# Attention with routing into an expert layer: a rebuilt beginning and a reordered tail of the first stage

### Which function is being tuned?

```python
# attention: B, H, S, D = 2, 8, 768, 64, in blocks; lam is one number for each head
intra = einsum('bhic,bhjc->bhij', qb, kb) * Dmask          # Dmask[i, j] = lam ** (i - j) for i >= j
out   = einsum('bhij,bhjd->bhid', intra, vb) + einsum('bhid,bhde->bhie', qb * lam_pow, kv_state)
kv_state = lam_block * kv_state + einsum('bhsd,bhse->bhde', kb * rev_pow, vb)
# experts: x is the attention's output, 2 x 768 rows of 512
for b in range(B):
    prev_e = -1
    for s in range(S):
        fresh_e = argmax(x[b, s] @ w_gate)
        e = fresh_e if s == 0 or sigmoid(x[b, s] @ w_local) < 0.5 or prev_e < 0 else prev_e
        prev_e = e
        out[b, s] = softmax(x[b, s] @ w_gate)[e] * (relu(x[b, s] @ w1[e]) @ w2[e])
# then: sigmoid(causal depthwise conv, 5 taps) * (x @ w_val), times w_out
```

### Which lines change?

The first half rebuilds the beginning. Router weights and convolution weights are loaded on the same queue as q, k and v, behind tile 1 and tile 3, and ScalarE copies the router weights into place. The zeros for clearing shrink from 2,048 to 512 columns, read repeatedly. VectorE makes the scores' decay table first and puts the decay of q and the routing constants behind the masks of tiles 0 and 1; tile 1's scores get two banks of PSUM of their own. The second half reorders the tail: the slot numbers that `hot_slots` compares against are copied to PSUM, the choice of the last pair is made in two parts, tile 10 apart from tile 11, GpSimd scatters tile 6 one tile earlier and splits one half of weights later, and TensorE routes pair 4 before the last rows, has more warming there, and transposes the last choice before `late_rows` instead of after the first of them. `n_over` is read by TensorE and ScalarE after the first expert and no longer after the last.

```diff
@@ ScalarE's queue: loads
-            act.dma_start(w_x[:, :, P:P + E + 1], w_router).then_inc(router_in, 16)
-            act.dma_start(conv_c[:, :, :], conv_t).then_inc(conv_in, 16)
             act.wait_ge(ident_ok, 2)
-            nc.scalar.activation(w_x[:, :, 0:P], ident..., ACT.Copy).then_inc(w_x_ok, 1)
+            nc.scalar.activation(w_x[:, :, 0:P], ident..., ACT.Copy)
+            act.wait_ge(router_in, 16)
+            nc.scalar.activation(w_x[:, :, P:P + E + 1], router_sb[:, :, :], ACT.Copy).then_inc(w_x_ok, 2)
@@ SyncE's queue: loads
             load_tile(1)
+            sp.dma_start(router_sb[:, :, :], w_router).then_inc(router_in, 16)
             load_tile(2)
             load_tile(3)
+            sp.dma_start(conv_c[:, :, :], conv_t).then_inc(conv_in, 16)
@@ GpSimd
             for t in range(TILES - 1):
                 scale_qk(t + 1, (t + 1) % RING, (t + 1) % 2)
-                if t >= 4:
+                if 4 <= t < TILES - 2:
                     scatter(t - 4)
+                if t == TILES - 3:
+                    scatter(t - 3)
                 if t == TILES - 2:
                     scatter(t - 3)
                     low_late(TILES - 4)
                     low_late(TILES - 3)
-                half = {6: 0, 8: 1, 9: 2, 10: 3}.get(t)
+                half = {6: 0, 8: 1, 9: 2}.get(t)
                 if half is not None:
                     split_lo_half(half // 2, half % 2)
-            pool.wait_ge(slot_hot_ok, 1)
             low_late(TILES - 2)
             low_late(TILES - 1)
+            split_lo_half(1, 1)
@@ VectorE
+        def score_bank(t, s):
+            return bank[2 + s] if t == 1 else ps_scores[s]
...
+            mask(0)
+            mask(1)
+            add_state(0)
+            query_decay()
+            sum_logits(0)
+            add_state(1)
+            routing_constants()
+            for t in range(B, TILES):
                 mask(t)
...
+                if t == KEPT:
+                    dve.wait_ge(slot_iota_ok, 1)
+                    nc.vector.tensor_copy(slot_iota_ps, slot_iota[:, :])
...
+            choose_last(0)
             hot_slots(TILES - 4)
             hot_slots(TILES - 3)
             sum_logits(TILES - 1)
-            choose(TILES // B - 1)
+            choose_last(1)
             run_experts(TILES // B - 1)
@@ hot_slots
-                nc.vector.tensor_scalar(slot_hots[...], slot_iota[:, :], ps_routed(t // B)[:, t % B, E:E + 1], None,
+                nc.vector.tensor_scalar(slot_hots[...], slot_iota_ps, ps_routed(t // B)[:, t % B, E:E + 1], None,
@@ TensorE
-            warm(24, ps_route)
+            warm(14, ps_route, D)
             pe.wait_ge(ident_ok, 2)
-            for t in range(TILES):
+            scores(0)
+            warm(2, ps_route)
+            scores(1)
+            keys_values(0)
+            within(0)
+            keys_values(1)
+            rows_and_logits(0)
+            within(1)
+            for t in range(B, TILES):
                 scores(t)
...
-            warm(3, bank[0])
+            route(TILES // B - 2)
+            warm(2, bank[0])
             rows_and_logits(TILES - 1)
-            route(TILES // B - 2)
+            warm(11, bank[0], Q)
             early_rows()
+            transpose_pick(TILES // B - 1)
             late_rows(TILES - 4)
-            transpose_pick(TILES // B - 1)
             late_rows(TILES - 3)
             route(TILES // B - 1)
             late_rows(TILES - 2)
...
             expert(0, True, True)
+            n_over = pe.snap(pe.value_load(n_over_i[0:1, 0:1], min_val=0, max_val=OVER))
```

More of the change, by code:

```diff
@@ L82, in moe_kernel @@
         q_decay = sb("q_decay", [P, PAIRS, P])
-        zeros = sb("zeros", [P, UNIT])
+        zeros = sb("zeros", [P, DM])
+        router_sb = sb("router_sb", [P, DT, E + 1])
         no_add = sb("no_add", [P, P])
@@ L179, in moe_kernel @@
         ones8_ps = ps_kv[:, PAIRS * D + E:PAIRS * D + 2 * E]
+        slot_iota_ps = ps_kv[:, 0:CAP]
         ones_ps = ps_pick[0:BOTH, P:2 * P]
@@ L213, in moe_kernel @@
         decay_ok = sem("decay_ok")
+        route_const_ok = sem("route_const_ok")
         q_decay_ok = sem("q_decay_ok")
@@ L388, in _ @@
             load_tile(1)
+            sp.dma_start(router_sb[:, :, :], w_router).then_inc(router_in, 16)
             load_tile(2)
             load_tile(3)
+            sp.dma_start(conv_c[:, :, :], conv_t).then_inc(conv_in, 16)
             def clear_slots(n):
                 rows = SLOTS * P * UNIT // (SLOTS * DM)
-                sp.dma_start(x_slots[n * rows:(n + 1) * rows, :].rearrange("(p a) n -> p (a n)", p=P),
-                             zeros[:, :]).then_inc(slots_zero, 16)
+                sp.dma_start(x_slots[n * rows:(n + 1) * rows, :].rearrange("(p a) n -> p a n", p=P),
+                             zeros[:, :].unsqueeze(1).broadcast_to([P, UNIT // DM, DM])).then_inc(slots_zero, 16)
             sp.wait_ge(zeros_ok, 1)
@@ L495, in _ @@
                            allow_small_or_imprecise_dtypes=True).then_inc(rows_ok, 1)
-            nc.gpsimd.memset(zeros[:, 2 * P:UNIT], 0.0).then_inc(zeros_ok, 1)
+            nc.gpsimd.memset(zeros[:, 2 * P:DM], 0.0).then_inc(zeros_ok, 1)
             pool.wait_ge(decay_ok, 1)
@@ L578, in _ @@
                     for dst in (x_over, y_over):
-                        pool.dma_start(dst[n:n + m, :].rearrange("(p a) n -> p (a n)", p=P),
-                                       zeros[:, 0:m // P * DM]).then_inc(over_zero, 16)
+                        pool.dma_start(dst[n:n + m, :].rearrange("(p a) n -> p a n", p=P),
+                                       zeros[:, :].unsqueeze(1).broadcast_to([P, m // P, DM])).then_inc(over_zero, 16)
                 pool.wait_ge(over_zero, 16 * 2 * -(-OVER * CAP // rows))
@@ L622, in _ @@
         def _(act):
-            act.dma_start(w_x[:, :, P:P + E + 1], w_router).then_inc(router_in, 16)
-            act.dma_start(conv_c[:, :, :], conv_t).then_inc(conv_in, 16)
             act.wait_ge(ident_ok, 2)
-            nc.scalar.activation(w_x[:, :, 0:P], ident[:, :].unsqueeze(1).broadcast_to([P, DT, P]),
-                                 ACT.Copy).then_inc(w_x_ok, 1)
+            nc.scalar.activation(w_x[:, :, 0:P], ident[:, :].unsqueeze(1).broadcast_to([P, DT, P]), ACT.Copy)
+            act.wait_ge(router_in, 16)
+            nc.scalar.activation(w_x[:, :, P:P + E + 1], router_sb[:, :, :], ACT.Copy).then_inc(w_x_ok, 2)
             def keep_x(t):
@@ L749, in _ @@
             expert(0, True, True)
+            act.wait_ge(routed_ok, 1)
+            n_over = act.snap(act.value_load(n_over_i[0:1, 0:1], min_val=0, max_val=OVER))
             with act.Fori(1, E - 1) as e:
@@ L752, in _ @@
             expert(E - 1, True, False)
-            act.wait_ge(routed_ok, 1)
-            n_over = act.snap(act.value_load(n_over_i[0:1, 0:1], min_val=0, max_val=OVER))
             with act.If(n_over > 0):
@@ L770, in _ @@
                 act.wait_ge(again_lo, 2)
+                act.wait_ge(over_gathered, 16 * TILES)
+                act.wait_ge(again_yT, 1)
             def high_yT(k):
@@ L827, in keep_out @@
                     nc.scalar.activation(out_sb[:, n % 2, cols], out_bank[:, 0:DM // 2], ACT.Copy).then_inc(out_kept, 1)
-            with act.If(n_over > 0):
-                act.wait_ge(over_gathered, 16 * TILES)
-                act.wait_ge(again_yT, 1)
             high_yT(0)
@@ L908, in _ @@
             nc.vector.memset(other_count[:, :], 0.0)
+            nc.vector.memset(hold[:, :], 0.0)
             nc.vector.memset(member_rank[:, :, :].bitcast(F32), 0.0)
@@ L912, in _ @@
             dve.wait_ge(lam_in, 16)
[L913 to L916, removed]
             dve.wait_ge(ident_ok, 2)
@@ L921, in _ @@
             link(last)
[L922 to L932, removed]
@@ L933, in _, with query_decay @@
-            link(nc.vector.tensor_copy(k_decay[:, :, :], decay[:, :, :, P - 1:P].rearrange("p s a o -> p a (s o)")))
-            nc.vector.memset(hold[:, :], 0.0).then_inc(decay_ok, 1)
+            nc.vector.tensor_copy(k_decay[:, :, :], decay[:, :, :, P - 1:P].rearrange("p s a o -> p a (s o)")).then_inc(decay_ok, 1)
+            def query_decay():
+                for s in range(2):
+                    r = slice(s * D, (s + 1) * D)
+                    last = nc.vector.tensor_copy(lam_pair[r, :], lam_all[r, :].rearrange("p (a s) -> p s a", s=2)[:, s, :])
+                link(last)
+                for a in range(PAIRS):
+                    last = nc.vector.tensor_tensor_scan(q_decay[:, a, :], lam_pair[:, a:a + 1].broadcast_to([P, P]),
+                                                        no_add[:, :], 1.0, ALU.mult, ALU.add)
+                last.then_inc(q_decay_ok, 1)
@@ new lines, in routing_constants @@
+            def routing_constants():
+                dve.wait_ge(consts_ok, 5)
+                nc.vector.memset(fresh_below[0:1, :], ALWAYS_FRESH)
+                nc.vector.tensor_copy(iota8_ps, iota8[:, :])
```

(59 more changed lines are left out.)

### Where does the old version spend its time?

One profiled execution on the slowest core, in us unless ns is written; L12 is line 12 of the kernel. 1 busy time (PEld: TensorE's weight loads), 2 busy tenths in 40 slices (PEclk: granted clock), 3 DMA queues, 4 the chain that ended last, 5 costly groups with the idle time before them and its releaser, 6 DMA issues.

```text
span 345.5 us, 6795 instructions
## 1 busy us (share of the span) xinstructions
PE 337.1 (98%) x2566; PEld 307.4 (89%) x2566; DVE 230.3 (67%) x504; ACT 177.4 (51%) x300; POOL 80.5 (23%) x79
## 2 busy tenths in 40 slices
PE   8999999789999999999999999999999999999996
PEld 8888888679989889899899898998999898889986
DVE  6658778767985826717629357277183799999910
ACT  2144656313734535717446357265373887577422
POOL 3554699933681000000000000000220650000000
PEclk9999999969999999999999999999999999999999
DMA  7999996344796693793764936936321450100112
GB/s 195 417 338 363 381 406 224 123 121 141 245 350 220 201 352 122 257 338 106 271 236 126 351 130 229 351 112 245 124 65 47 139 155 31 61 32 30 64 61 91
DMA packets 31676, 67.84 MB, mean 196 GB/s; under 512 B 3409, under 2 KB 3921, under 8 KB 31520
## 3 DMA queue, kind: packets, MB, share of 16 engines
q1 hardware_dynamic: 25760, 56.11, 46.0%
q0 software_dynamic: 2880, 7.14, 6.3%
q10 hardware_dynamic: 3008, 4.22, 3.3%
HBM read 55.08 MB, written 14.68 MB: 202 GB/s over the span
## 4 chain that ended last, share of the span: by engine, by line
PE 73%; POOL 7%; DVE 6%; issue 5%; DMA 4%; ACT 3%; POOLq 0%; ACTq 0%; DVEq 0%; SPq 0%
PE bank L1314 70%; POOL x_slots L564 2%; DMA x_slots<-zeros,empty_u 2%; DVE w_raw L1245 2%; POOL w_sp L533 2%; DMA x_in<-x_slots 2%; PE bank L1467 2%; POOL x_slots L525 1%; DVE w_sp L1209 1%; ACT w_raw L793 1%; DMA x_slots<-x_all,slot_u 1%; POOL q_scaled L507 1%; DVE w_sp L1031 1%; ACT w_raw L795 1%; PE bank L1406 1%
## 5 line engine op out<-in xcount | busy, mean ns | idle before, releaser
L1314 PE MATMUL bank<-w_sp,h_sp 128*128 128x512 f32 (+1 forms) x480 | 106.8, 381 | 0.1
L1314 PEld LDWEIGHTS bank<-w_sp,h_sp 128*128 128x128 f32 x480 | 86.3, 188 | 16.7 <-DVE w_raw L1260 0.3
L1314 PE MATMUL bank<-x_sp,w_sp 128*128 128x256 f32 x768 | 93.6, 283 | 0.0
L1314 PEld LDWEIGHTS bank<-x_sp,w_sp 128*128 128x128 f32 x768 | 93.0, 192 | 0.5
L1031 DVE TENSOR_TENSOR w_sp<-w_raw,w_sp 128x1024 fp32r<-128x1024 f32 x64 | 75.5, 1221 | 10.8 <-ACT w_sp L653 10.4
L653 ACT ACTIVATE w_sp<-w_raw 128x1024 fp32r<-128x1024 f32 x68 | 68.4, 1056 | 13.6 <-PE bank L1314 13.6
L1122 DVE SCALAR_TENSOR_TENSOR h_sp<-bank,h_sp 128x512 fp32r<-128x512 f32 x32 | 22.0, 689 | 56.6 <-ACT h_sp L692 56.6
L692 ACT ACTIVATE h_sp<-bank 128x512 fp32r<-128x512 f32 x32 | 19.1, 598 | 46.7 <-PE bank L1314 46.7
L596 POOL DMA_INDIRECT x_all<-y_slots,early_u x3 | 3.9, 1286 | 143.6 <-DMA y_slots<-y_out 143.0
L1314 PE MATMUL bank<-w_sp 128*128 128x384 f32 x192 | 35.4, 338 | 0.5 <-ACT w_sp L779 0.5
L1314 PEld LDWEIGHTS bank<-w_sp 128*128 128x128 f32 x192 | 33.4, 188 | 2.0 <-DVE w_sp L1209 0.8
(11 more groups left out here) (160 smaller groups left out, 396.8 us busy)
## 6 DMA issues: line engine op xcount, KB each, us to landing
w_raw<-w SPq DMA_DIRECT2D x32, 1024.0 KB, 5.4
qkv_sb<-qkv SPq DMA_DIRECT2D x22, 512.0 KB, 8.0
x_in<-x_slots SPq DMA_DIRECT2D x7, 512.0 KB, 6.6
y_slots<-y_out ACTq DMA_DIRECT2D x7, 512.0 KB, 5.3
out<-x_in SPq DMA_DIRECT2D x11, 256.0 KB, 2.0
x_slots<-zeros SPq DMA_DIRECT2D x1, 1024.0 KB, 13.2
w_raw<-w_val SPq DMA_DIRECT2D x1, 1024.0 KB, 5.5
w_raw<-w_out SPq DMA_DIRECT2D x1, 1024.0 KB, 7.4
```

The costliest lines, as they stand in the source:

```text
L1314: return nc.tensor.matmul(o, lhsT, rhs, start=start, stop=stop, skip_group_check=free)
```

### How fast was the old version?

| | before |
|---|---|
| time, median of 3 runs | 347.31 us |
| the profiled execution's own time | 347.79 us |
| span in the trace | 345.5 us |
| TensorE busy | 337.1 us (98%) |
| VectorE busy | 230.3 us (67%) |
| ScalarE busy | 177.4 us (51%) |
| GpSimd busy | 80.5 us (23%) |
| DMA, mean over the span | 196 GB/s |

### What happened to the run time?

New time over old: 1.0079, so slower.

The changed kernel takes 349.27 us (median of 7 runs, 348.62 to 349.53), where the kernel before takes 347.31 us beside it (7 runs, 345.52 to 348.36). The ratio is 1.0079 with a 95% interval of 1.006 to 1.0098: it is slower, by about 2.7 us, where a gain of 3.3 us was forecast.

The account below looks back on a forecast made before the run. TensorE hardly stops from the first expert, so its start at 78.5 us bounds the kernel. Beginning 1.8 us, clock 1.5 us and little net from the choice sum to about 3.3 us: 344.0 us, range 341.5 to 346.2.

Parts of the forecast that it names:

- From the first expert on nothing changes.: From the first expert, at 78.5 us, TensorE hardly stops; the change is worth what it moves in that start.
- The beginning puts tile 2 1.8 us earlier, and the tiles behind keep that.: At the start: tile 2 starts 1.8 us earlier, and later tiles, back to back on TensorE, keep that.
- GpSimd's wait eats the 2 us of the shorter choice.: Tail: tile 6's scatter waits for slot numbers, TensorE's tile 11 comes about 2 us later, cancelling ranks about 2 us earlier.
- The late rows keep the clock and give back 1.5 us.: Tail: the last 16 late matmuls, 3.43 us, give back 1.5 us through warming and shorter gaps; even chances or better.
- The comparisons from PSUM are short.: Tail: two slot number comparisons, 1.23 us each from SBUF beside GpSimd's split, should be short from PSUM.
- The reading of `n_over` might stop TensorE.: After the first expert: reading `n_over` there stops TensorE where it was hidden before; part of the 348.8 us case.
- The strongest way to the other side: GpSimd's wait costs over 2 us, its gap lowers the late rows' clock, reading `n_over` stops TensorE: 348.8 us.

Follow-up runs that it names:

- the repaired kernel: The changed kernel with tile 6's scatter put back behind the scaling of tile 11's q and the 14 warmings at 128 columns: 343.77 us, ratio 0.9916.
- All three kernels with 2,542 matmuls: Rebuilt beginning with old tail, 353.17 us; same with `n_over` read after the first expert, 351.98; changed kernel, scatter back, full warming, 10 narrow warmings out, 348.17.
- the two pairs of kernels: Rebuilt beginning with old tail, without and with 10 narrow warmings ahead of the early rows; changed kernel with scatter back and full warming, 1 or 11 narrow warmings there.
- the first pair: Rebuilt beginning with the old tail, 353.17 us, and the same with 10 narrow warmings added ahead of the early rows, 348.22 us.
- the two partners without the stop: Rebuilt beginning with old tail plus 10 narrow warmings, 348.22 us; changed kernel with scatter put back, full warming and all 11 narrow warmings, 343.77 us.

### Why was the prediction wrong?

Two halves made the loss. The largest single cause is in the tail: GpSimd, which works in order, was given tile 6's scatter ahead of a split and of the scaling of tile 11's q, before the slot numbers were there. It idled 2.98 us for them, TensorE then idled 2.88 us for the scaled q, and tile 11 ran near the lower clock behind it. With the scatter alone put back behind the scaling, the changed kernel went from a ratio of 1.0079 to 0.9969, 345.53 us: the placement costs 1.1%, 3.8 us. That eats what the rest of the tail gains: the reordered tail alone took 346.48 us, a ratio of 1.0014. The second cause is the rebuilt beginning, forecast as a gain of 1.8 us: it costs 1.7 us with the old tail and 2.3 us with the new one, by narrow warming and by constants that stand in front of a mask.

Point by point:

- **From the first expert on nothing changes.** Right: 267.0 us before and 266.9 us after from its first matmul to the end.
- **The beginning puts tile 2 1.8 us earlier, and the tiles behind keep that.** This step failed, and it is the larger miss. Tile 2 came 0.36 us earlier and tile 3 came 0.73 us later. The prediction counted what the loads and the masks allow, and took the rest for unchanged. Two things in the diff were not priced. The warming was cut to 64 columns as well as to 14 matmuls, and behind it the scores of tiles 0 and 1 took 2.08 and 1.68 us where 16 such matmuls took 1.16; with the 14 warmings at 128 columns the kernel with the scatter put back gained 1.8 us, from 345.53 to 343.77 us. And the routing constants now stood on VectorE ahead of tile 2's mask: copies of 8 by 8 elements that took 0.15 us in the kernel before took up to 1.22 us while GpSimd scaled q and k. Moved to where VectorE idles, they gave back another 0.9 us. Together the two are more than the 1.7 to 2.3 us that the beginning costs: without them it should be a gain, but a smaller one than 1.8 us. That is a difference of runs with different tails; the repaired beginning was not timed with the old one.
- **GpSimd's wait eats the 2 us of the shorter choice.** Right in kind, and the wait was named with its length ahead of the run, but too small by half. This is the second step that failed. Forecast were q's scaling 3 us later and TensorE's tile 11 2 us later; measured were 4.66 and 3.69 us, of which 0.7 us is the beginning's lag. The forecast let the scatter start when the slot numbers were ready; it started 1.15 us behind them (60.18 to 61.33 us). And its sum left out what the gap does to the clock: the 16 matmuls behind it took 1.74 instead of 1.09 us, the next 16 took 1.98. The early rows, which the forecast had 2 us late, were 5.6 us late. About 1.2 us of that is the added warming: their loads had landed by about 72.5 us, and TensorE, late from tile 11, was still at narrow warming and started the rows at 73.72 us without idling. That 1.2 us is an estimate from these rows; the warming was not taken out of this kernel.
- **The late rows keep the clock and give back 1.5 us.** Right in size: the last 16 took 2.15 us instead of 3.43, a gain of 1.3 us. The clock was lost earlier instead, in tile 11. That the warming keeps it is not shown: with 10 of the 11 narrow warmings taken out of the repaired kernel the last 16 still took 2.17 us.
- **The comparisons from PSUM are short.** Right, but the changed kernel itself does not show it: its two took 0.88 us instead of 2.46 while GpSimd was idle. With the scatter put back two of them ran beside GpSimd's work and took 0.87 us. Where GpSimd is idle, PSUM is the slower source: the kernel before took 0.63 us for its last two comparisons from SBUF.
- **The reading of `n_over` might stop TensorE.** It does not: with the reading back in its old place the changed kernel took 349.09 us.
- **The strongest way to the other side gives 348.8 us.** Close to the 349.27 us measured, in part by luck: GpSimd's wait did cost more and the gap did lower the clock, though for tile 11 and not for the late rows; the reading of `n_over` cost nothing, and the beginning, which it left as a gain, was a loss.

The sum: 3.3 us of gain forecast, 2.7 us of loss measured. The beginning accounts for 3.5 us of the 6.0 us between them (1.8 forecast, -1.7 measured, with the old tail and TensorE's program at the changed kernel's length). That leaves about 2.5 us for the tail, forecast as a gain of 1.5 us; alone it measured a loss of 0.5 us, with an interval that includes none, so the last half microsecond belongs to no half by itself. With the scatter, the warming and the constants repaired the same change took 342.89 us, 3.7 us less than the kernel before, and the pieces that the prediction counted as gains are in that number. The stated range ended at 346.2 us, too low for a forecast that had sized a wait on the path only roughly and had taken the beginning's gain as sure.

Not settled: in the tail alone the wait was there in the trace, and yet the kernel took 346.48 us, no more than the kernel before. Half of its executions had a mean granted clock of 1.000 and were near 346 us, the other half had less and were longer. What decides between them in a kernel was not tried.

### What carries over to other kernels?

Before an item is moved ahead in an in-order queue, put down when its input is ready and when the item behind it is needed; the wait it brings is paid by everything behind it, and with a slower clock too if TensorE runs dry for it. Treat the width of warming matmuls as a part of the critical path, check that warming ahead of a load ends before the load lands, and price small instructions that are moved under another engine's work by their durations there, not by those where they stood. Compare variants at the same length of TensorE's program, or look at the branch points of the trace first: a stop of 3 us there can pass for the effect of a change 200 us away.

### What did the runs show of the hardware?

**Behind narrow warming at the kernel's start the next matmuls are slow, and the clock's row does not show it.** 28 matmul halves of 64 columns took 6.24 us and of 128 columns 5.93 us, so the narrow ones save no time; behind the narrow ones 16 matmuls took 2.08 us, behind the wide ones 1.16 us. In both traces the granted clock of this stretch reads 1.00 (from 7.30 to 9.50 us above for the narrow warming), which is the level of 2.4 GHz; the durations contradict it. Later in the kernel the row and the durations agree (0.56 and 0.59, and 1.74 to 1.98 us instead of 1.09). Narrow matmuls are not always followed by slow ones: in the changed kernel's tail, where TensorE had been at work before, 22 halves of 32 columns were followed by the 8 matmuls of the early rows in 1.07 us.

**GpSimd stretches small copies of VectorE.** In the timeline of the changed kernel above, the copy of 8 by 8 elements that starts at 17.97 us ends at 19.19 us, with GpSimd's scaling, which ran from 17.89 to 19.17 us; alone it takes 0.15 us. The Trainium skill, "SBUF — State Buffer", section "Who interferes with whom", says that a copy or cast of VectorE in its two-port modes and a GpSimd instruction exclude each other for the whole instruction, whichever starts first. The ends of the two instructions agree with that here; which mode the copy ran in, the trace does not say. Two comparisons that read PSUM took 0.87 us beside GpSimd's work in the kernel with the scatter put back, where two from SBUF had taken 2.46 us in the kernel before, as the page has it for an instruction with at most one input in SBUF outside those modes. With GpSimd idle a pair took 0.88 us from PSUM, in the changed kernel, and 0.63 us from SBUF, in the kernel before.

**TensorE can stop at a branch, depending on the length of the code ahead.** All three kernels with 2,542 matmuls in the trace idle 2.5 to 3.6 us behind the last expert, where the program jumps over the part for overfull experts; all kernels with 2,562 or more do not, whatever else differs. The next 36 matmuls run slower each time, 8.1 to 9.3 us instead of 6.5, with a granted clock down to 0.50 or 0.51. In the two pairs of kernels that differ only by these warmings the stop goes with 5.0 us (353.17 against 348.22 us) and 4.4 us (348.17 against 343.77 us); in the first pair 1.1 us of that lies ahead of the first expert in the traces and is not the stop. The Trainium skill, "Runtime: NRT & Kernel Launch", section "Instruction fetch mechanics", says that instructions are fetched ahead in blocks and in sequence, and that a taken branch whose target lies outside the fetched blocks waits for a transfer. That would make the stop hang on where the branch and its target fall. The traces' own transfers of instructions fit: in each of the three kernels with the stop, one block of 16 KB starts on queue q8 within 0.8 us of the moment that TensorE runs out of work (at 272.4 us in the stop from 271.65 to 275.27 us), and none in the 19 us before it. In the two partners without the stop a block starts while TensorE still works, at 266.4 and 261.5 us. The block takes 1.0 to 1.2 us; what the rest of the stop is, no row shows, and that q8 serves TensorE is inferred from how many blocks it moves.
